# Attention: two projections of a pair side by side in TensorE's order, and the exps reordered to match

### What does this kernel compute?

```python
def phi(x):
    proj = np.einsum('bhsd,df->bhsf', x, w_phi)
    proj = proj - np.max(np.abs(proj), axis=-1, keepdims=True)
    return np.concatenate([np.exp(proj), np.exp(-proj)], axis=-1)
q_p, k_p = (phi(q), phi(k))
kv = np.einsum('bhsf,bhsd->bhfd', k_p, v)
z = np.sum(k_p, axis=2)
num = np.einsum('bhsf,bhfd->bhsd', q_p, kv)
den = np.einsum('bhsf,bhf->bhs', q_p, z)[..., None] + 1e-06
return (num / den).astype(np.float32)
# then:  h = x @ w_in;  x = (h * cos(h)) @ w_out;  then the experts
```

### What does the change do?

TensorE's order in a step starts with the first half of the key-value products and then has the projections of chunks 0 and 1 directly behind each other; the transposes of q's first chunk follow them. ScalarE's exps of the new pair's chunk 0 move behind the denominators and the second exps of q, and those of chunk 1 behind the third exps of q. VectorE's and GpSimd's orders, the waits and the amount of work stay as they are.

```diff
@@ TensorE, step
+                        key_values(0)
                         project(0)
+                        project(1)
                         transpose_q(0)
-                        key_values(0)
-                        project(1)
                         numerators(1)
                         transpose_q(1)
                         key_values(1)
@@ ScalarE, step
                         exp_k(pair_before, 2)
                         exp_q(0)
-                        exp_k(now, 0)
                         denominators(1)
                         exp_q(1)
+                        exp_k(now, 0)
+                        exp_q(2)
                         exp_k(now, 1)
-                        exp_q(2)
                         denominators(0)
```

### What does the profiler show before the change?

One profiled execution on the slowest core, in us unless ns is written; L12 is line 12 of the kernel. 1 busy time (PEld: TensorE's weight loads), 2 busy tenths in 40 slices (PEclk: granted clock), 3 DMA queues, 4 the chain that ended last, 5 costly groups with the idle time before them and its releaser, 6 DMA issues. The chain is left out here.

```text
span 1815.6 us, 30175 instructions
## 1 busy us (share of the span) xinstructions
PE 1740.6 (96%) x9360; PEld 1441.5 (79%) x9361; DVE 1146.5 (63%) x1829; ACT 753.4 (41%) x1707; POOL 416.5 (23%) x544
## 2 busy tenths in 40 slices
PE   8999999996999999999999999998499999999997
PEld 7888888884888888888888888887478888888885
DVE  6888888885867777777777777765622222222222
ACT  6776777773444444444444444433011111111111
POOL 2222222222323232323232323100211212212111
PEclk9999999998999999999999999999699999999999
DMA  4434344432444444444444444300672115111510
GB/s 155 158 121 159 127 151 140 138 113 100 150 171 157 168 153 167 156 165 159 149 169 150 173 147 178 122 1 23 258 276 113 46 35 226 41 40 46 221 41 28
DMA packets 75947, 240.20 MB, mean 132 GB/s; under 512 B 9390, under 2 KB 9518, under 8 KB 70768
## 3 DMA queue, kind: packets, MB, share of 16 engines
q1 hardware_dynamic: 66928, 209.87, 32.4%
q0 software_dynamic: 8960, 29.63, 4.6%
HBM read 144.04 MB, written 96.21 MB: 132 GB/s over the span
## 5 line engine op out<-in xcount | busy, mean ns | idle before, releaser
L753 PE MATMUL ps_h<-x_hi,w_in_split 128*128 128x512 f32 x1152 | 384.5, 395 | 9.2 <-DVE x_lo L961 9.2
L766 PE MATMUL ps_y<-w_out_split,g_hi 128*128 128x512 f32 x1152 | 356.0, 390 | 5.5 <-DVE g_lo L975 5.2
L702 POOL TENSOR_TENSOR e_split<-e_split 128x512 fp32r<-128x512 f32 x128 | 165.4, 1292 | 475.4 <-ACT e_split L858 475.4
L753 PEld LDWEIGHTS ps_h<-x_hi,w_in_split 128*128 128x128 f32 x1152 | 217.7, 189 | 54.9 <-DVE x_lo L961 10.0
L766 PEld LDWEIGHTS ps_y<-w_out_split,g_hi 128*128 128x128 f32 x1152 | 215.7, 188 | 53.2 <-DVE g_lo L975 8.9
L852 ACT ACTIVATE angle<-angle,half_pi 128x512 f32<-128x512 f32 x144 | 104.5, 725 | 303.3 <-DVE angle L995 303.3
L753 PE MATMUL ps_h<-x_lo,w_in_split 128*128 128x512 f32 x576 | 225.7, 392 | 0.0
L766 PE MATMUL ps_y<-w_out_split,g_lo 128*128 128x512 f32 x576 | 224.7, 390 | 0.0
L1289 PE MATMUL ps_out<-w_sb,t_hi 128*128 x624 | 199.6, 401 | 1.8 <-DVE t_lo L1456 1.8
L1276 PE MATMUL ps_hid<-w_sb,r_hi 128*128 x624 | 176.1, 404 | 2.6 <-DVE r_lo L1436 1.8
L983 DVE TENSOR_SCALAR turns<-turns 128x512 f32<-128x512 f32 x144 | 73.5, 510 | 144.4 <-ACT turns L840 137.1
(11 more groups left out here) (179 smaller groups left out, 3026.5 us busy)
## 6 DMA issues: line engine op xcount, KB each, us to landing
expert_weights_split<-e_split SPq DMA_DIRECT2D x128, 512.0 KB, 2.6
w_sb<-expert_weights_split SPq DMA_DIRECT2D x40, 1024.0 KB, 6.2
e_split<-in_moe_w SPq DMA_DIRECT2D x128, 256.0 KB, 2.6
vv<-in_v_pad SPq DMA_DIRECT2D x32, 640.0 KB, 3.8
place<-in_qk_t SPq DMA_DIRECT2D x16, 576.0 KB, 5.9
qk<-in_qk_t SPq DMA_DIRECT2D x16, 576.0 KB, 6.0
x_transposed<-room POOLq DMA_DIRECT2D x32, 288.0 KB, 5.6
x_rows<-place SPq DMA_DIRECT2D x9, 1024.0 KB, 5.1
```

What stands on the lines that cost most here:

```text
L702: nc.gpsimd.tensor_tensor(e_split[f % 2][:, 1, :], e_split[f % 2][:, 1, :].bitcast(F32), e_split[f % 2][:, 0, :].bitcast(F32), ALU.subtrac ...
L753: ins = nc.tensor.matmul(ps_h[bank(f)][:, :], w, x[:, c, :], start=(c == 0 and w is hi and x is x_hi[b]), stop=(c == KD - 1 and w is lo))
L766: ins = nc.tensor.matmul(ps_y[j][:, :], x, wout_s[:, f, s, :], start=(f == 0 and n == 0), stop=(f == FT - 1 and n == 2))
```

### How fast was the old version?

| what | us |
|---|---|
| time, median of 3 | 1815.35 (1815.33 to 1817.62) |
| profiled execution, its own time | 1817.52 |
| its span in the trace | 1815.6 |
| TensorE busy in the span | 1740.6 |
| VectorE busy | 1146.5 |
| ScalarE busy | 753.4 |
| GpSimd busy | 416.5 |

### Faster or slower?

The edit saved 0.56% of the run time.

The changed kernel took 1807.69 us (median of 5, 1804.98 to 1807.94), beside 1815.67 us for the kernel before (median of 5). The ratio of the executions is 0.9944 (95% interval 0.9933 to 0.9956), so it is 8 to 12 us faster; the quotient of the two medians, 0.9956, lies at the upper end of that interval. The profiled execution took 1807.94 us with a span of 1806.0 us.

What follows compares the result with a forecast made beforehand. The prediction took TensorE to bound the attention stage, then VectorE's chain: 12.71 − 0.50 = 12.21 us a pair, with 0.1 allowed about 12.3. Over 32 pairs that saves about 13 us, giving 1803 us, range 1796 to 1812.

Steps and rivals of the forecast that it cites:

- The wait before the first projection put down to the switch, not to the releaser named: TensorE, first projection: its weights come 0.39 us late because matmul height changes from 128 to 64 rows, not through VectorE's subtraction.
- About 0.36 us for the switch and some 0.1 on the way out: TensorE, around the projections: one height switch fewer per pair saves about 0.36 us, and leaving them some 0.1 more.
- VectorE's chain as the new limit, 12.71 less its two waits of 0.31 and 0.19: VectorE, reciprocal to last product: this chain becomes the limit; without its waits for ScalarE and TensorE a pair takes 12.21 us.
- ScalarE's later exps of chunk 0 as about in time for the third projection, at 0.1 us: ScalarE: exps of chunk 0 end about when the third projection wants their buffer; 0.1 us a pair allowed.
- The strongest way to slower: Third projection waits about 1 us per pair for chunk 0's exps: pair 12.9 us, kernel 1822 us; chance of slower 0.11.
- 32 pairs at 0.4 us, 13 us: Whole attention stage: 0.4 us less in each of 32 pairs, about 13 us in total.

### Why was the prediction close, and what it had wrong?

**The main cause.** The kernel became faster because TensorE's way from the first-half to the second-half numerators became 0.41 us shorter in every pair, 6.18 us instead of 6.59, and a pair now takes 12.32 us instead of 12.71. It is shorter because TensorE passes four times per pair, not six, between 128-row matmuls and the 64-row projections. With the first transposes put back between the two projections, which restores two passages and leaves all else of the change, the way was 6.58 us again and the kernel took 1816.72 us, as long as before. The projections are the only 64-row work here, so the runs show the price of passing to and from them; that it is their height that counts is the likely reading, not a tested one.

**What a passage costs.** In the trace of the kernel before, the transposes' first weights load at 203.17 us, while the last projection matmul ends at 203.24 by the trace's model; the first projection's load comes at 202.30 and the numerators before it end at 200.17 + 2.20 = 202.37. Between works of one height the load runs ahead: the key-value loads start at 203.45, and the transposes before them end at 203.17 + 0.55 = 203.72. So by the modelled ends a load across a change of height starts 0.07 us before the matmul ahead of it ends, and one without a change 0.27 us before. Behind the longer numerators (288 columns) the next work starts later still: they hold TensorE for 2.14 us when a projection follows and 1.80 when key-value products do. The Trainium skill, TensorE: Matmul & The Clock Gate, section "Step-by-step: what each phase is for", says that TensorE pulls weight loads ahead of matmuls in flight when the row groups don't conflict, or when the load goes to the background weight buffer. The trace agrees where the height stays, with the lead of 0.27 us; across a change of height only 0.07 us of it was left in these rows.

**The wait before the first projection put down to the switch, not to the releaser named: right.** The profile named VectorE's subtraction of a later chunk, for which this projection has no wait. The change left VectorE's order alone, and the numerators now hold TensorE 1.80 us instead of 2.14.

**About 0.36 us for the switch and some 0.1 on the way out: near in sum, 0.41 against 0.46, not in its parts.** The numerators gave back 0.34 us, but the key-value products that now follow them took 0.14 more, 2.57 us instead of 2.43; their loads took 2.44 us instead of 2.31. The two projections side by side gave back 0.21 (1.53 us instead of 0.87 + 0.87). So the way in and the way out saved about 0.2 us each.

**VectorE's chain as the new limit, 12.71 less its two waits of 0.31 and 0.19: the step that failed, though 12.3 us a pair came out.** Only the wait of 0.31 us went. VectorE's copy still waited 0.19 us for TensorE's key-value products, its first reciprocal still 0.77 for the denominators. The limit remained TensorE's order, with VectorE's copy and first product in it: the saving per pair, 0.39 us, is what TensorE's way between the numerators lost, 0.41, within the rounding of the rows. That 12.21 us for VectorE's chain and 0.1 us for the third projection came to 12.3 was luck.

**ScalarE's later exps of chunk 0 as about in time for the third projection, at 0.1 us: right, and at no cost.** The projection's first load now comes at 208.61 us, 0.12 us after ScalarE's last exp of chunk 0 ends, and TensorE's idle time before it is 0.34 us instead of 0.17. Yet the first-half numerators behind it came no later relative to the second-half ones (6.14 us against 6.13). They start behind VectorE's copy and first product in both kernels, 1.31 us after the copy starts against 1.29, and their own idle time fell from 0.36 to 0.15 us: the later projection only filled a wait that was there. The strongest way to slower, the third projection waiting about 1 us for these exps, did not happen in the change. A wait of that size on ScalarE arose the other way round, with TensorE's order changed alone: there the copies of the denominators stood behind the exps of chunk 0, VectorE's reciprocal waited 1.02 us, a pair took 13.20 us and the kernel 1833.0 us. So ScalarE's new order is needed, yet with it alone the kernel took 1817.01 us, ratio 1.0001, since ScalarE then only waited 2.80 us for numerators that came when they always had.

**32 pairs at 0.4 us, 13 us: mis-sized.** From the first copy of the key-value products to the last, the trace went from 392.8 to 381.0 us, 11.8 us less. That is 31 steps at 0.38 us. But the first copy came 2.5 us later:

```profile
L473 DVE COPY room<-ps_kv x16: 691/692/693, 21.0 to 402.4; 128x512 f32<-128x512 f32 x16
L473 DVE COPY kvs<-ps_kv x16: 691/692/693, 33.7 to 413.8; 128x512 f32<-128x512 f32 x16
```

that is the kernel before (durations in ns, then first and last start in us), and this the changed one:

```profile
L473 DVE COPY room<-ps_kv x16: 690/692/693, 23.5 to 393.1; 128x512 f32<-128x512 f32 x16
L473 DVE COPY kvs<-ps_kv x16: 690/691/692, 35.8 to 404.5; 128x512 f32<-128x512 f32 x16
```

In the second step, the first with key-value products, these now stand in front of a projection, and the trace shows them at about half pace. The row below it is TensorE's and the other engines' busy time from 12 to 18 us, with the granted clock, third from the end, at 1.00:

```profile
12.91 4.34 PEld L338 LDWEIGHTS ps_kv<-vv,kp 128*128 128x128 f32 x20 [0.22 <-ACT kp L410]
...
12.00:18.00 6.00, 6.00 (x36) 5.55 (x36) 1.58 (x3) 2.39 (x9) 0.20 (x1) 1.00 0.42 142
```

The same loads took 2.31 us in the kernel before. This start was not in the sum. 11.8 − 2.5 leaves 9.3 us at the last copy, and the spans of the two traces differ by 9.6 us, 1815.6 against 1806.0; the median times differ by 8.0 us, with an interval of 8 to 12 us. With the old orders put back in that step alone, the kernel took 1806.43 us, which can't be told from 1807.69, and there too these loads took 4.10 us, with the granted clock recorded at 0.50, its level of 1.2 GHz. So the start is a term of 2 us or so that goes with TensorE's pace. In the trace just named the record shows that this pace is the clock; in that of the changed kernel it doesn't. Why the pace rose later in these traces stays open, the order or chance. The five executions of the changed kernel alone spread from 1804.98 to 1807.94 us, which is as much as this term.

### What carries over to other kernels?

When TensorE is nearly always busy, look at the start-to-start times of its pieces rather than its busy share: here two passages fewer between 128-row and 64-row work saved 0.41 us a pair, with no instruction removed. An order moved on one engine may need the consumer's order moved with it; ScalarE's half alone gave nothing (1817.01 us), TensorE's alone cost 17 us, and the two together gained 8 to 12. Count a gain per step only over the steps that have it, and look at the first steps by themselves.

### What did the hardware show that was not expected?

The busy share can't show these seams: TensorE was busy 98.79 of 100 us before and 98.91 after, though 26 more matmul records fit into the second. And at the start the record of the granted clock can miss the lower level. With the old orders put back in the second step the record shows 0.50, the level of 1.2 GHz, from 12 to 18 us, and 20 weight loads took 4.10 us. In the trace of the changed kernel the record shows 1.00 over the same stretch, the level of 2.4 GHz, yet the same loads took 4.34 us where later ones took 2.31, near the ratio of the two levels. So the column alone doesn't tell the pace of the first 18 us; the loads' own times do.
